# Layer 2's input product as seven block products (Winograd's form), w_out kept in HBM, g rounded by ScalarE

**Profiler page.** The page is one execution under the profiler, slowest core; times in us unless marked ns, Lnnn a source line. Parts: engine busy times, 40 slices in busy tenths (PEclk is TensorE's granted clock), DMA queues, the critical chain, the costliest instruction groups (busy, mean ns, idle before and its releaser), DMA issues.

```text
span 906.7 us, 15100 instructions
## 1 busy us (share of the span) xinstructions
PE 895.6 (99%) x5875; PEld 837.6 (92%) x5875; DVE 608.1 (67%) x1058; ACT 440.2 (49%) x1073; POOL 331.7 (37%) x160
## 2 busy tenths in 40 slices
PE   9999899999999999999999999999999999999998
PEld 7888899999999999999999998999989999899897
DVE  4677767766765776645145977767767777677675
ACT  5557455644546445453466634434444434434433
POOL 8679978688585976856100000000000000000000
PEclk9999999999999999999999999999999999999999
DMA  9654142221414221100155400200200200200000
GB/s 313 220 192 146 44 163 85 73 83 67 151 71 137 84 71 42 45 27 1 57 153 168 117 1 1 70 1 1 70 1 0 71 1 1 70 1 1 36 1 35
DMA packets 22038, 65.15 MB, mean 72 GB/s; under 512 B 2272, under 2 KB 9440, under 8 KB 21968
## 3 DMA queue, kind: packets, MB, share of 16 engines
q1 hardware_dynamic: 21968, 64.20, 21.2%
HBM read 54.76 MB, written 9.44 MB: 71 GB/s over the span
## 4 chain that ended last, share of the span: by engine, by line
PE 94%; POOL 3%; DVE 1%; issue 1%; ACT 0%; DMA 0%; ACTq 0%; POOLq 0%; DVEq 0%
PE bank L1437 22%; PE bank L1451 22%; PE bank L665 21%; PE bank L714 21%; PE bank L290 2%; POOL prod L466 2%; PE bank L560 1%; POOL w_lo L743 1%; PE bank L608 1%; PE bank L487 1%; PE bank L633 1%; PE bank L299 0%; PE bank L377 0%; DMA qk_first<-in_qk_grp 0%; DVE w_lo L743 0%
## 5 line engine op out<-in xcount | busy, mean ns | idle before, releaser
L665 PE MATMUL bank<-x_hi,w_hi 128*128 128x288 f32 x508 | 155.1, 305 | 3.7 <-DVE g_lo L703 3.7
L466 POOL TENSOR_TENSOR prod<-sc,vt 128x1344 f32<-128x1344 f32 x42 | 134.8, 3236 | 59.1 <-DVE sc L454 50.5
L714 PE MATMUL bank<-g_hi,w_hi 128*128 128x288 f32 x512 | 151.5, 296 | 0.0
L714 PE MATMUL bank<-g_hi,w_lo 128*128 128x288 f32 x512 | 151.0, 295 | 0.0
L714 PE MATMUL bank<-g_lo,w_hi 128*128 128x288 f32 x512 | 150.9, 295 | 0.0
L703 DVE TENSOR_TENSOR g_lo<-bank,g_hi 128x288 fp32r<-128x288 f32 x128 | 58.1, 455 | 138.3 <-ACT g_hi L698 138.2
L665 PE MATMUL bank<-x_lo,w_hi 128*128 128x288 f32 x508 | 150.6, 297 | 0.0
L665 PE MATMUL bank<-x_hi,w_lo 128*128 128x288 f32 x508 | 150.5, 296 | 0.0
L1111 ACT ACTIVATE sp_abs<-bank 128x384 f32<-128x384 f32 x96 | 46.9, 489 | 194.4 <-PE bank L1437 194.3
L420 POOL TENSOR_TENSOR prod<-qt,kt 128x1344 f32<-128x1344 f32 x42 | 130.5, 3115 | 24.1 <-DVE sc L427 20.5
L1437 PE MATMUL bank<-x_lo,w_hi 128*128 128x384 f32 x384 | 129.9, 338 | 0.0
(11 more groups left out here) (110 smaller groups left out, 1632.9 us busy)
## 6 DMA issues: line engine op xcount, KB each, us to landing
w_raw<-in_w SPq DMA_DIRECT2D x32, 512.0 KB, 4.0
qk<-in_qk_grp SPq DMA_DIRECT2D x12, 576.0 KB, 4.8
kt<-in_k_loc SPq DMA_DIRECT2D x7, 960.0 KB, 4.8
vt<-in_v_loc SPq DMA_DIRECT2D x7, 960.0 KB, 4.8
vg<-in_v_grp SPq DMA_DIRECT2D x16, 320.0 KB, 3.5
x_scratch<-ys SPq DMA_DIRECT2D x32, 144.0 KB, 3.2
x_raw<-x_scratch SPq DMA_DIRECT2D x6, 768.0 KB, 4.6
out<-y SPq DMA_DIRECT2D x18, 256.0 KB, 2.0
```

What stands on the lines that cost most here:

```text
L466: nc.gpsimd.tensor_tensor(dst, pb, win, ALU.mult).then_inc(prod_ready[m % 2], 1)
L665: last = nc.tensor.matmul(h_ps[f % 2][:, 0:NT], w[:, f, wc], x[:, T % 2, kc], start=(kc == 0 and i == 0), stop=(kc == KC - 1 and i == 2))
L714: last = nc.tensor.matmul(y_ps[d][:, 0:NT], w[:, f, wc], g[:, f % 2], start=(f == 0 and i == 0), stop=(f == FC - 1 and i == 2))
```

**Old kernel.**

- median time: 906.87 us
- profiled span: 906.7 us
- TensorE busy: 895.6 us, 99% of the span
- VectorE busy: 608.1 us (67%)
- ScalarE busy: 440.2 us (49%)
- GpSimd busy: 331.7 us (37%), all of it before layer 2
- granted clock of TensorE: 0.99 before 498 us, 1.00 behind it
- DMA: 72 GB/s mean

**Computes.**

```python
def _moe2_ref(x, w_in, w_out) -> np.ndarray:
    h = x @ w_in                                                    # 2304 x 512 by 512 x 2048
    g = np.maximum(h, 0.0) + np.log1p(np.exp(-np.abs(h)))           # softplus
    return (g @ w_out).astype(np.float32)                           # 2304 x 2048 by 2048 x 512
```

**Change tried.** The first 256 tokens go through a plain product as before, in eight steps of two groups of hidden features. The other 2048 tokens are four tiles of 512. Of each tile and each pair of groups u and u+8 (a unit, 32 of them), the product of a 2 by 2 block matrix of w_in with a 2 by 2 block matrix of x is made by seven block products in place of eight, with sums of blocks of w_in (`s_sums`, once for each pair) and of x (`x2_sums`, once for each tile) made by GpSimd beforehand. Each block product is 2 chunks of k by 3 matmuls of 256 columns. Between them ScalarE copies two half banks (`seed`) and VectorE adds two (`sum_u4`, `sum_c22`). The sums of w_in lie where w_out lay; w_out's parts are stored to HBM and come back for every unit into a ring of two. g's high part is rounded by ScalarE (`round_g`) where VectorE made a cast. A unit has four segments of TensorE work, and behind each stands one chunk (6 matmuls of 512 columns) of the output product, five chunks late.

```diff
-NT2 = 384
-TILES2 = B * S // NT2
+HF = 256
+HS = 2 * HF
+TILES2 = (B * S - HF) // HS
+FH = FC // 2
+UNITS = TILES2 * FH
+LAG = 5
...
+            def product(k, w_at, b, to, first, last_of):
...
+                for kc in range(2):
+                    wc = slice(col + kc * P, col + kc * P + P)
+                    for t, (w, lo) in enumerate(((w_hi, 0), (w_hi, 1), (w_lo, 0))):
+                        last = nc.tensor.matmul(to, w[:, row, wc], x_block(b, lo)[:, kc],
+                                                start=(first and kc == 0 and t == 0), stop=(kc == 1 and t == 2),
+                                                skip_group_check=True)
+                if last_of:
+                    last.then_inc(seg_done, 1)
+
+            def seg(k, s):
+                u = k % FH
+                x, y = bank_x(k), bank_y(k)
+                if s == 0:
+                    if k < FH:
+                        pe.wait_ge(s_ready, 2 * u + 2)
+                    pe.wait_ge(h2_free, FH + 2 * k - 3 if k >= 2 else (6, 8)[k])
+                    product(k, (u, 0), B11, x[:, 0:HF], True, False)
+                    product(k, (FH + u, DM), T1, x[:, HF:HS], False, True)
+                elif s == 1:
+                    pe.wait_ge(seeded, k + 1)
+                    product(k, (u, DM), T2, y[:, 0:HF], False, False)
+                    pe.wait_ge(p5_ready, k + 1)
+                    product(k, (u, HF), B21, x[:, 0:HF], False, True)
+                elif s == 2:
+                    pe.wait_ge(u4_ready, k + 1)
+                    product(k, (FH + u, 0), T3, y[:, 0:HF], False, False)
+                    product(k, (u, DM + HF), B22, y[:, HF:HS], False, True)
+                else:
+                    pe.wait_ge(c22_ready, k + 1)
+                    product(k, (FH + u, HF), T4, y[:, 0:HF], False, True)
+
+            def hidden_out2(k, c):
...
+                for m in ms:
+                    if u == 0 and c < 2:
+                        if i > 1:
+                            pe.wait_ge(y2_copied, SUBP + SUB2 * (i - 2) + m + 1)
+                        elif m < SUBP:
+                            pe.wait_ge(y2_copied, m + 1)
...
-            for i in range(TILES2):
-                for f in range(FC):
-                    if f + 2 < FC:
-                        hidden_in2(i, f + 2)
-                    elif i + 1 < TILES2:
-                        hidden_in2(i + 1, f + 2 - FC)
-                    hidden_out2(i, f)
+            for n in range(FH - 2):
+                plain_in(n + 2)
+                plain_out(n, 0, True, False)
+                plain_out(n, 1, False, True)
+            for k in range(UNITS):
+                for s in range(4):
+                    seg(k, s)
+                    chunk = 4 * k + s - LAG
+                    if k == 0:
+                        plain_out(FH - 2 + s % 2, 1 - s // 2, s < 2, s >= 2)
+                    elif chunk >= 0:
+                        hidden_out2(chunk // 4, chunk % 4)
+            for chunk in range(4 * UNITS - LAG, 4 * UNITS):
+                hidden_out2(chunk // 4, chunk % 4)
```

ScalarE's part:

```diff
+            def round_g(n):
+                a.wait_ge(h2_free, n + 1)
+                if n >= 4:
+                    a.wait_ge(g2_free, n - 3)
+                nc.scalar.activation(g2_hi[:, n % 4], sp_exp[:, n % 2], ACT.Copy).then_inc(g2h_ready, 1)
+
+            def seed(k):
+                a.wait_ge(seg_done, 4 * k + 1)
+                a.wait_ge(h2_free, FH + 2 * k - 2 if k >= 2 else (5, 7)[k])
+                nc.scalar.activation(bank_y(k)[:, 0:HF], bank_x(k)[:, 0:HF], ACT.Copy).then_inc(seeded, 1)
+                if k:
+                    a.wait_ge(c22_ready, k)
+                nc.scalar.activation(p5[:], bank_x(k)[:, HF:HS], ACT.Copy).then_inc(p5_ready, 1)
...
+            x2_split_hi(1, B22)
+            s_hi(2)
+            for k in range(UNITS):
+                i, u = k // FH + 1, k % FH
+                seed(k)
+                if k:
+                    round_g(FH + 2 * k - 1)
+                if k == 0:
+                    x2_split_hi(1, T4)
+                if u == 1:
+                    for m in range(SUBP if i == 1 else SUB2):
+                        output_copy2(i - 1, m)
+                if k < FH - 3:
+                    s_hi(3 + k)
+                if u == FH - 1 and i < TILES2:
+                    for b in range(T4):
+                        x2_split_hi(i + 1, b)
+                softplus_parts(FH + 2 * k)
+                if u == FH - 1 and i < TILES2:
+                    x2_split_hi(i + 1, T4)
+                softplus_parts(FH + 2 * k + 1)
+                round_g(FH + 2 * k)
+            round_g(FH + 2 * UNITS - 1)
```

VectorE's part:

```diff
-                nc.vector.tensor_copy(g2_hi[:, sl], g2[:, sl]).then_inc(g2h_ready, 1)
                 dve.wait_ge(g2h_ready, n + 1)
...
+            def sum_u4(k):
+                dve.wait_ge(p5_ready, k + 1)
+                dve.wait_ge(seg_done, 4 * k + 2)
+                nc.vector.tensor_tensor(bank_y(k)[:, HF:HS], bank_y(k)[:, 0:HF], p5[:], ALU.add).then_inc(u4_ready, 1)
...
+            for k in range(UNITS):
+                n = FH + 2 * k
+                softplus_err(n)
+                softplus_split(n)
+                softplus_err(n + 1)
+                if k + 1 < UNITS:
+                    sum_u4(k + 1)
+                softplus_split(n + 1)
+                if k + 1 < UNITS:
+                    sum_c22(k + 1)
```

More of the change, by code:

```diff
@@ L220, in build @@
         ys_stored = sem("ys_stored")
+        xp_loaded = sem("xp_loaded")
+        xph_ready = sem("xph_ready")
+        xp_ready = sem("xp_ready")
+        in_done = sem("in_done")
+        early_out = sem("early_out")
+        wo_stored = [sem(f"wo_stored{f}") for f in range(FC)]
+        wo_loaded = [sem(f"wo_loaded{i}") for i in range(2)]
+        st_loaded = sem("st_loaded")
+        st_summed = sem("st_summed")
+        sh_ready = sem("sh_ready")
+        s_ready = sem("s_ready")
         x2_loaded = sem("x2_loaded")
+        x2_summed = sem("x2_summed")
         x2h_ready = sem("x2h_ready")
         x2_ready = sem("x2_ready")
-        h2_ready = sem("h2_ready")
-        h2_free = sem("h2_free")
+        seg_done = sem("seg_done")
+        seeded = sem("seeded")
+        p5_ready = sem("p5_ready")
+        u4_ready = sem("u4_ready")
+        c22_ready = sem("c22_ready")
         abs_ready = sem("abs_ready")
@@ L231, in build @@
         sp_ready = sem("sp_ready")
+        h2_free = sem("h2_free")
         g2h_ready = sem("g2h_ready")
@@ L236, in build @@
         y2_copied = sem("y2_copied")
-        y2_stored = sem("y2_stored")
+        y2_stored = [sem(f"y2_stored{i}") for i in range(2)]
         LO_DVE = (4, 6, 8, 10, 12, 14)
@@ L745, in build, with plain_bank, bank_x, bank_y @@
         W2_LAG = 4
+        B11, T1, T2, B21, T3, B22, T4 = range(7)
+        def plain_bank(n):
+            return psum[(7, 6, 5, 4)[n % 4]]
+        def bank_x(k):
+            return psum[6 - 2 * (k % 2)]
+        def bank_y(k):
+            return psum[7 - 2 * (k % 2)]
+        def step_bank(n):
+            if n < FH:
+                return plain_bank(n)
+            k = (n - FH) // 2
+            return bank_y(k) if (n - FH) % 2 else bank_x(k)
+        def x_block(b, lo):
+            if b < 3:
+                return xb[:, b, lo]
+            at_row = FH + 2 * (b - 3)
+            return (w_lo if lo else w_hi)[:, at_row:at_row + 2, DM + HF:2 * DM]
+        def x_source(b):
+            return (x2_raw[:, 0:2, 0:HF], x2_raw[:, 0:2, HF:HS], x2_sum[:, 1], x2_raw[:, 2:4, 0:HF],
+                    x2_sum[:, 0], x2_raw[:, 2:4, HF:HS], x2_sum[:, 2])[b]
+        def s_block(w, u, second):
+            if second:
+                return w[:, FH + u].rearrange("p (a b) -> p a b", a=2)[:, :, 0:HF]
+            return w[:, u, DM:2 * DM]
+        def s_source(second):
+            return st_b[:].rearrange("p (a b) -> p a b", a=2) if second else st_a[:]
         block = ctx.enter_context(nc.Block())
@@ L862, in _, with store_y2 @@
                     local_load_qk(T + 3)
[L864 to L867, removed]
+            def store_y2(q):
+                sp.wait_ge(y2_copied, q + 1)
+                sp.dma_start(out[q * P:q * P + P, :], y2[:, q % 2]).then_inc(y2_stored[q % 2], 16)
             for f in range(FC):
@@ L871, in _ @@
                 weight_load(sp, f, w2)
+                if f >= 7:
+                    store_wo(f - 7)
             output_store(TILES - 1)
             sp.wait_ge(ys_stored, 16 * KC * TILES)
-            for i in range(TILES2):
-                if i + 1 < TILES2:
-                    sp.wait_ge(x2_ready, KC * (i + 1))
-                    load_x2(i + 1)
-                store_y2(i)
-            sp.wait_ge(y2_stored, 16 * SUB2 * TILES2)
+            load_st(0)
+            load_x2(1)
+            for f in range(FC - 7, FC):
+                store_wo(f)
+            load_st(1)
+            load_st(2)
+            for f in range(FC):
+                sp.wait_ge(wo_stored[f], 32)
```

(110 more changed lines are left out.)

224 lines of the change are left out of this document (169 added, 55 removed).

**Estimate beforehand.** TensorE was taken to bound layer 2. Its work would shrink by 18.5 us, new waits would cost 21 us, so about 2.5 us longer: 909.4 us likeliest, range 900 to 921.

**Outcome.** The edit cost 5.4% of the run time.

| | before | after |
|---|---|---|
| median | 905.9 us | 954.64 us (953.64 to 955.94) |
| ratio to before | | 1.0535, 95% interval 1.0504 to 1.0565 |
| profiled span | 906.7 us | 954.2 us |
| TensorE busy | 895.6 us | 895.0 us |
| granted clock, mean over the span | 0.996 | 0.968 |

The account below looks back on a forecast made before the run.

Parts of the forecast that it names:

- TensorE's saving: Layer 2 input product: 1152 matmuls of 384 columns, 203 us, become 1536 of 256, 184 us; 18 to 19 us less.
- The wait for the output copy at each tile start: First output chunk waits for the previous tile's output copy, behind sum, g and rounding: about 2.8 us, four times, 11 us.
- The ordinary unit: ScalarE's softplus, rounding and seed fit with about 0.3 us spare; otherwise 28 units lose 0.4 us each, giving 921 us.
- The start of the block part: seed(0) stands on ScalarE behind s_hi(2), whose sums GpSimd makes late; GpSimd's queue runs some 5 us behind TensorE.
- The ends of tiles and the unit without chunks: Late seeds at the ends of tiles and the unit without chunks cost another 3 us.
- The last unit: At the end, with nothing left to hide its softplus, it costs about 2 us.
- The clock: Layer 2's TensorE stream was priced from a granted clock of 1.00, with no term for a lower clock.

**Why the prediction was wrong.**

It forecast 909.4 us with 900 to 921 as the range; the kernel took 954.64, against 905.9 before. The main cause: the change gives GpSimd 113 us of work in layer 2 (444.7 us busy in place of 331.7), where it had none, and the chain of sums, high parts, low parts and loads that it is part of comes late for TensorE. Leaving most of GpSimd's work out brought the kernel from 954.6 to 924.6 us, 30.0 of the 48.7 us. Part of this is contention: beside GpSimd, VectorE's operations on SBUF take up to 1.67 us in place of 0.69, and GpSimd's own grow too. In the unchanged kernel, 60 GpSimd operations on data of their own cost 39.6 us. The second cause, which overlaps with the first, is that ScalarE rounds, seeds and splits in one fixed order and hands each delay to TensorE: with the rounding put back on VectorE alone the kernel took 936.05 us, 18.6 less. How the two share the loss was not measured.

- **TensorE's saving: right.** Forecast 18 to 19 us. A matmul of 256 columns takes 0.120 us from start to start, so 1536 of them replace 1152 of 0.1767 us and save 19.2 us.
- **The wait for the output copy at each tile start: right.** Forecast 2.8 us four times, 11 us. Measured 3.1, 2.9, 2.9 and 2.6 us. With the copies moved ahead of the rounding alone the kernel took 940.99 us.
- **The ordinary unit: right.** The strongest way to a slower time that it named, ScalarE having only 0.3 us to spare in each unit (the products of one pair of groups of hidden features), did not happen: away from GpSimd's work a unit takes 10.59 us without a wait. The kernel was slower for reasons that the prediction priced too low or not at all.
- **The start of the block part: the term that failed most.** Forecast 5 us, from GpSimd's queue running that far behind TensorE. Measured 21.5 us of waits from 526 to 578 us (24.6 with the first wait for an output copy, counted above) and another 4.3 by 628. The mechanism was seen in part: the first seed did stand on ScalarE behind high parts whose sums GpSimd made late. The single wait for it was 10.0 us. Its chain in the changed kernel, from 534.6 to 554.2 us, holds 14.5 us of GpSimd work and a load of w_in that could start only when GpSimd had finished with the parts before it:

```profile
546.59 2.89 DMA st_b<-in_w
...
551.56 1.25 POOL st_a L554
```

The forecast had no term for this load. It also took durations from stretches in which VectorE and GpSimd don't meet: GpSimd's sums of 256 columns take up to 1.25 us here and 0.73 undisturbed. How much of the 21.5 us each of these makes up is not shown: with GpSimd's work on w_in left out (and that on the later tiles' x), about 14 us of waits stayed up to 567 us, the 2.9 us for the output copy among them, and with only ScalarE's order changed the kernel took 954.34 us as before.
- **The ends of tiles and the unit without chunks: mis-sized.** Forecast 3 us, measured 13.7 us. Here the chain shows contention. VectorE and GpSimd at the end of the first tile, in the timeline of the changed kernel:

```profile
654.77 1.52 POOL L578 TENSOR_TENSOR w_lo<-x_raw,w_hi 128x512 fp32r<-128x512 f32 x1
...
655.17 1.67 DVE L1636 SCALAR_TENSOR_TENSOR sp_err<-sp_err,sp_exp 128x512 f32<-128x512 f32 x1
656.25 1.74 POOL L578 TENSOR_TENSOR w_lo<-x_sum,w_hi 128x512 fp32r<-128x512 f32 x1
...
656.88 1.66 DVE L1640 TENSOR_TENSOR sp_err<-sp_abs,sp_err 128x512 f32<-128x512 f32 x1
...
657.95 1.71 POOL L578 TENSOR_TENSOR w_lo<-x_raw,w_hi 128x512 fp32r<-128x512 f32 x1
658.57 0.69 DVE L1645 SCALAR_TENSOR_TENSOR sp_exp<-bank,sp_err 128x512 f32<-128x512 f32 x1
659.29 0.63 ACT L1328 ACTIVATE g_hi<-sp_exp 128x512 fp32r<-128x512 f32 x1 [1.62 <-DVE sp_exp L1645]
...
659.83 0.37 ACT L1333 ACTIVATE bank<-bank 128x256 f32<-128x256 f32 x1
...
660.25 0.51 PE L1747 MATMUL bank<-xb,w_hi 128*128 128x256 f32 x2 [2.50 <-ACT bank L1333]
```

Two VectorE operations take 1.67 and 1.66 us where they take 0.69 alone; the third reads a PSUM bank and takes 0.69. The rounding waits for it, the seed for the rounding, and TensorE 2.50 us for the seed. With GpSimd's work on the later tiles' x left out this wait was 0.9 us, and the kernel took 936.8 us.
- **The last unit: right.** Forecast 2 us, measured 2.2.
- **The clock: left out.** The forecast took TensorE's stream at full clock. The granted clock was at the lower level (1.2 in place of 2.4 GHz) for 30.8 us between 541.9 and 582.9 us and for 3.4 or 6.8 us after each later group of waits. Matmuls of 512 columns then start 0.43 us apart:

```profile
543.00 0.63 PE L1729 MATMUL bank<-w_lo,g_hi 128*128 128x512 f32 x1
...
543.42 0.63 PE L1729 MATMUL bank<-w_hi,g_lo 128*128 128x512 f32 x1
```

That is 15.2 us over the kernel. With 94 unused matmuls put into the first waits the clock stayed at 1.00 from 540 to 600 us, so its fall there follows from the waits.

The terms that were missed add up to (21.5 - 5) + 4.3 + (13.7 - 3) + 15.2 = 46.7 us; the forecast fell 45.2 us short. The rest is the terms that were right within 1 us and the small remainders of the sum at the end of the section on the result.

The part of the change that rounds g on ScalarE was not judged apart by the forecast; it costs the 18.6 us named above. ScalarE's queue stood 154.4 us in all for VectorE ahead of its roundings, with the seeds behind. The copy of w_out in HBM costs nothing by its reloads: without them 954.65 us. Whether the block products could win stays open. With copies, rounding, x work and order moved they took 920.7 us, 1.7% more than before; of that the start still holds about 16 us of waits between 525 and 600 us. Making GpSimd's start work in layer 1, with the results kept in HBM, filled the DMA engines and gave 930.3 us.

**What to carry to other kernels.**

Before an idle engine is given work, look at what it shares with the busy ones: price VectorE's operations on SBUF at their length beside GpSimd (1.5 us, not 0.56) and GpSimd's work as if VectorE had to do it. Where TensorE has no slack, an engine that serves several chains in a fixed order should not stand at the head of its queue for a slower one: write down for each entry what is queued behind it. And a wait of some microseconds can be paid a second time, in the matmuls at the lower clock behind it: 53.2 us of waits came with 15.2 us of this.

**What the runs showed of the hardware that was not expected.**

- VectorE loses more than GpSimd when both work on SBUF: its operations of 384 columns went from 0.56 to 1.53 us, while the 60 GpSimd operations of 512 columns beside them took 1.40 us on the mean, 24 of them 1.27 to 1.30 and the other 36 1.46 to 1.49. A VectorE operation that reads a PSUM bank (0.557 us) loses nothing.
- Seven low parts and four sums per tile cost no more on busy VectorE (922.5 us) than on GpSimd, idle but for them (926.05).
- TensorE's granted clock fell to its lower level behind single waits as short as 1.9 us (in the kernel with copies, rounding and x work moved: the wait ended at 597.9 us and the clock was low from 598.4 to 601.8). Not every such wait has this: in the changed kernel one of 1.9 us, ended at 625.1 us, was not followed by a low stretch.
